# First tile's second MLP directly behind its first, activations in PSUM, and a clamp from PSUM

**Trace summary.** How to read it: one execution, slowest core, us unless ns; L and a number is a source line. 1 busy time by engine, 2 the same in 40 slices (tenths; PEclk the granted TensorE clock), 3 DMA queues, 4 the chain that set the end, 5 groups by cost and what they waited for, 6 DMA issues and landing times.

```text
span 1204.3 us, 15887 instructions
## 1 busy us (share of the span) xinstructions
PE 1188.3 (99%) x5266; PEld 978.9 (81%) x5266; DVE 1042.4 (87%) x1747; ACT 791.8 (66%) x1427; POOL 3.0 (0%) x9
## 2 busy tenths in 40 slices
PE   8989999999999999999999999999999999999998
PEld 7868888788888888888888888888888888888877
DVE  8999898897989989898898988979899898977765
ACT  5876666666666666667666666666666666667654
POOL 1000000000000000000000000000000000000000
PEclk9999999999999999999999999999999999999999
DMA  7320102011010101101011020110101010000001
GB/s 219 111 62 9 42 14 50 8 18 39 14 50 13 43 8 19 46 15 50 3 20 42 14 51 9 18 38 16 49 14 47 4 20 8 14 14 6 8 1 27
DMA packets 112422, 37.74 MB, mean 31 GB/s; under 512 B 101338, under 2 KB 107990, under 8 KB 112340
## 3 DMA queue, kind: packets, MB, share of 16 engines
q1 hardware_dynamic: 112196, 36.54, 12.7%
q10 hardware_dynamic: 144, 0.20, 0.0%
HBM read 24.89 MB, written 6.29 MB: 26 GB/s over the span
## 4 chain that ended last, share of the span: by engine, by line
DVE 59%; PE 20%; ACT 14%; issue 6%; DMA 0%; ACTq 0%; DVEq 0%
DVE act_lo L794 16%; DVE act_full L805 11%; PE hidden L426 10%; DVE act_full L822 9%; ACT act_hi L598 7%; DVE mixed L713 5%; DVE product L708 5%; DVE curve L802 4%; ACT curve L617 3%; PE sum_main L460 2%; PE sum_tail L461 2%; PE sum_tail L458 2%; PE sum_main L456 2%; PE sum_main L457 2%; ACT curve L610 1%
## 5 line engine op out<-in xcount | busy, mean ns | idle before, releaser
L598 ACT ACTIVATE act_hi<-act_full 128x512 fp32r<-128x512 f32 x512 | 323.2, 632 | 353.2 <-DVE act_full L805 246.1
L794 DVE TENSOR_TENSOR act_lo<-act_full,act_hi 128x512 fp32r<-128x512 f32 x512 | 349.6, 687 | 116.8 <-ACT act_hi L598 112.9
L426 PE MATMUL hidden<-in_hi,up_hi 128*128 128x512 f32 x512 | 201.0, 393 | 8.3 <-issue 4.7
L460 PE MATMUL sum_main<-act_lo,down_hi 128*128 128x512 f32 x511 | 200.7, 393 | 2.4 <-DVE act_lo L794 1.3
L426 PE MATMUL hidden<-in_tail,up_tail_hi 128*128 128x512 f32 x512 | 199.9, 390 | 0.2 <-DVE in_tail L733 0.2
L426 PE MATMUL hidden<-in_lo,up_hi 128*128 128x512 f32 x512 | 199.9, 390 | 0.0
L426 PE MATMUL hidden<-in_hi,up_lo 128*128 128x512 f32 x512 | 199.8, 390 | 0.0
L426 PE MATMUL hidden<-in_tail,up_tail_lo 128*128 128x512 f32 x512 | 199.6, 390 | 0.0
L456 PE MATMUL sum_main<-act_hi,down_hi 128*128 128x512 f32 x511 | 199.3, 390 | 0.0
L458 PE MATMUL sum_tail<-act_hi,down_tail 128*128 128x512 f32 x511 | 199.3, 390 | 0.0
L457 PE MATMUL sum_main<-act_hi,down_lo 128*128 128x512 f32 x511 | 199.3, 390 | 0.0
(11 more groups left out here) (97 smaller groups left out, 1049.8 us busy)
## 6 DMA issues: line engine op xcount, KB each, us to landing
x_win<-in_x SPq DMA_DIRECT2D x14, 960.0 KB
out<-raw_up SPq DMA_DIRECT2D x360, 16.0 KB, 1.5
in_lo<-result SPq DMA_DIRECT2D x224, 16.0 KB, 1.8
raw_down<-in_moe_w_out SPq DMA_DIRECT2D x8, 384.0 KB, 4.4
raw_up<-in_moe_w_in SPq DMA_DIRECT2D x8, 256.0 KB, 3.2
raw_up_tail<-in_moe_w_in SPq DMA_DIRECT2D x16, 128.0 KB, 4.0
logits<-in_weight_gen SPq DMA_DIRECT2D x16, 112.0 KB, 2.2
end_main<-result SPq DMA_DIRECT2D x112, 16.0 KB, 1.8
```

The costliest lines, as they stand in the source:

```text
L426: last = nc.tensor.matmul(bank[:, :], w[m][:, c * P:(c + 1) * P], v[m][b][:, :], start=k == 0, stop=k == 4)
L460: nc.tensor.matmul(main[:, :], down_hi[m][:, c, :], lo[:, :], start=False, stop=final)
L598: nc.scalar.activation(act_hi[q % 4][:, :], act_full[q % 2][:, :], ACT.Copy).then_inc(act_hi_ready, 1)
L794: nc.vector.tensor_tensor(act_lo[q % 4][:, :], act_full[q % 2][:, :], act_hi[q % 4][:, :].bitcast(FP32), ALU.subtract).then_inc(act_lo_rea ...
```

**Timings so far.**

- median of 3 runs: 1207.29 us (1206.45 to 1207.63)
- the profiled execution: 1206.13 us, span 1204.3 us
- TensorE busy: 1188.3 us (99%), granted clock 0.999
- VectorE busy: 1042.4 us (87%)
- ScalarE busy: 791.8 us (66%)
- GpSimd busy: 3.0 us

**Reference program.**

```python
# depthwise mixing: softmax over 7 taps, per position and head
w = exp(w - max(w)); w = w / (sum(w) + 1e-9)
out[b,s,h,:] = sum_k w[b,s,h,k] * x_pad[b, s+k, h, :]      # 8192 positions x 192
# first MLP, 192 -> 2048 -> 192
h = x @ w_in
g = where(h >= 1, h, where(h <= -1, 0.0, (h + 1) ** 2 / 4))
x = g @ w_out
# second MLP, 192 -> 2048 -> 192
h = x @ w_in2
g = h - tanh(h)
out = g @ w_out2
```

**Patch.** Three things are done together. The order of the first halves becomes first, first, second (tile 0), first, first (tile 1), second (tile 0); behind the second half all down passes of tile 0 are done at once (drain) and the second MLP's input is made there. In every half of the first MLP VectorE clamps h to [-1, 1] straight from PSUM and ScalarE squares 0.5c + 0.5, without a relu. The activation (max, or h - tanh) is written back over h in its PSUM bank, and hi and lo are made from there, so that the bank is free for TensorE only once lo is made. With this go: GpSimd makes the lo parts of the weights, the softmax's probabilities have two buffers and a counter apart from that of the mixing, and the logits and the window of a tile are loaded on separate waits.

```diff
 
 
         curve = [sb(f"curve{i}", [P, TOK]) for i in range(2)]
-        act_full = [sb(f"act_full{i}", [P, TOK]) for i in range(2)]
         act_hi = [sb(f"act_hi{i}", [P, TOK], FP32R) for i in range(4)]
         act_lo = [sb(f"act_lo{i}", [P, TOK], FP32R) for i in range(4)]
 
...
             Half(FIRST, Tile(0, 0), 0, 0, sums=SECOND, new_weights=True,
-                 attention=attend(TILE1, SOFTMAX[2:], (0, 0, 0, 0)) + attend(TILE1, PRODUCTS, range(1, 8)),
-                 turn=TILE1, turn_products=tuple(zip((4, 5, 6, 7), PRODUCTS)),
...
-                 turn=TILE1, turn_at=(3, 4), turn_products=tuple(zip((0, 1, 2), PRODUCTS[4:])),
-                 attention=attend(TILE2, SOFTMAX, (2, 3, 6, 6, 7, 7), exp=5),
-                 splits=((0, 3, 1), (1, 3, 2), (2, 3, 3), (4, 4, 0), (5, 4, 1), (6, 4, 2), (7, 4, 3))),
-            Half(FIRST, TILE1, 0, 2 * HC, mid=Tile(0, 0), mid_sums=SECOND,
-                 attention=attend(TILE2, MIXING[0:2], (6, 7)),
-                 splits=((0, 5, 0), (1, 5, 1), (3, 5, 2), (7, 5, 3))),
-            Half(SECOND, Tile(0, 0), 0, 3 * HC, new_weights=True,
-                 attention=attend(TILE2, MIXING[2:10], range(8)),
-                 splits=tuple((q, 6 + q // PARTS, q % PARTS) for q in range(2 * PARTS))),
-            Half(FIRST, TILE1, 1, 4 * HC, flip=TILE2, flip_at=2,
-                 attention=attend(TILE2, MIXING[10:], (0, 1, 2)) + attend(TILE3, SOFTMAX, (3, 4, 6, 6, 7, 7), exp=5)),
-            Half(SECOND, Tile(0, 0), 1, 5 * HC, new_weights=True, mid=TILE1, turn=TILE2, turn_at=(2, 3),
-                 attention=attend(TILE3, MIXING[:2], (0, 1))),
+                 attention=attend(TILE1, SOFTMAX, (2, 3, 5, 5, 6, 6), exp=4),
+                 splits=((0, 1, 2), (1, 1, 3), (2, 2, 0), (3, 2, 1), (5, 2, 2), (6, 2, 3), (7, 3, 0))),
+            Half(FIRST, Tile(0, 0), 1, HC, sums=SECOND, new_weights=True, drain=True,
+                 last_products=PRODUCTS[:3],
+                 attention=attend(TILE2, SOFTMAX, (0, 1, 3, 3, 4, 4), exp=2) + attend(TILE1, PRODUCTS[:3], (5, 6, 7)),
+                 splits=((0, 3, 1), (1, 3, 2), (2, 3, 3), (3, 4, 0), (4, 4, 1), (5, 4, 2), (6, 4, 3))),
+            Half(SECOND, Tile(0, 0), 0, 2 * HC, new_weights=True,
+                 turn=TILE1, turn_at=(5, 6), turn_products=tuple(zip((1, 2, 3, 4), PRODUCTS[3:])),
+                 attention=attend(TILE1, PRODUCTS[3:], (0, 1, 2, 3)),
+                 splits=((0, 5, 0), (0, 5, 1), (1, 5, 2), (2, 5, 3))),
+            Half(FIRST, TILE1, 0, 3 * HC,
+                 attention=attend(TILE2, MIXING[:8], range(8)),
+                 splits=((0, 6, 0), (1, 6, 1), (2, 6, 2), (3, 6, 3), (4, 7, 0), (5, 7, 1), (6, 7, 2), (7, 7, 3))),
+            Half(FIRST, TILE1, 1, 4 * HC, flip=TILE2, flip_at=5,
+                 attention=attend(TILE2, MIXING[8:], range(5)) + attend(TILE3, SOFTMAX[:2], (6, 7))),
+            Half(SECOND, Tile(0, 0), 1, 5 * HC, new_weights=True, mid=TILE1, turn=TILE2, turn_at=(5, 6),
+                 attention=attend(TILE3, SOFTMAX[2:], (1, 1, 2, 2), exp=0) + attend(TILE3, MIXING[:2], (3, 4))),
         ]
         for c in range(1, TILES - 1):
             HALVES += body(c)
         HALVES += [Half(SECOND, tile_of(TILES - 1), h, 2 * CH * TILES - CH + h * HC, sums=FIRST,
                         end=(tile_of(TILES - 2), None)[h]) for h in range(2)]
+        curves = 0
+        for half in HALVES:
+            if not half.direct:
+                half.c0, curves = curves, curves + HC
...
+            for at, (lo, raw, hi) in enumerate(((up_lo, raw_up, up_hi), (up_tail_lo, raw_up_tail, up_tail_hi))):
+                pool.wait_ge(weights_hi, at + 1)
+                nc.gpsimd.tensor_tensor(lo[0][:, 0:P], raw[0][:, 0:P], hi[0][:, 0:P].bitcast(FP32),
+                                        ALU.subtract).then_inc(first_lo, 1)
+            for piece in range(2 * PIECES):
+                m, c, i = piece // PIECES, piece % PIECES, piece % 2
+                skip = P if piece == 0 else 0
+                cols, chunks = slice(c * PF + skip, (c + 1) * PF), slice(c * PC, (c + 1) * PC)
+                for part, (lo, raw, hi) in enumerate((
+                    (up_lo[m][:, cols], raw_up[i][:, skip:PF], up_hi[m][:, cols]),
+                    (up_tail_lo[m][:, cols], raw_up_tail[i][:, skip:PF], up_tail_hi[m][:, cols]),
+                    (down_lo[m][:, chunks, :], raw_down[i][:, :, 0:P], down_hi[m][:, chunks, :]),
+                    (down_tail[m][:, chunks, TAIL:P], raw_down[i][:, :, P:D], down_tail[m][:, chunks, 0:TAIL]),
+                )):
+                    pool.wait_ge(weights_hi, piece * PARTS + part + 1)
+                    nc.gpsimd.tensor_tensor(lo, raw, hi.bitcast(FP32), ALU.subtract).then_inc(weights_lo, 1)
+
 
...
                     pe.wait_ge(x_hi_ready, ph.s * 2 + 1)
                 if ph.h == 0 and q == 0 and m == SECOND:
-                    pe.wait_ge(mid_ready, ph.s + 1)
+                    pe.wait_ge(mid_hi_ready, ph.s + 1)
                 if n >= 4:
-                    pe.wait_ge(act_ready, n - 3)
+                    pe.wait_ge(act_lo_ready, n - 3)
                 bank, c = hidden[q % 4], ph.h * HC + q
                 passes = ((up_hi, in_hi), (up_lo, in_hi), (up_hi, in_lo), (up_tail_hi, in_tail), (up_tail_lo, in_tail))
                 for k, (w, v) in enumerate(passes):
                     if ph.h == 0 and q == 0 and m == FIRST and k in (2, 3):
                         pe.wait_ge(x_lo_ready, ph.s * 2 + k - 1)
+                    if ph.h == 0 and q == 0 and m == SECOND and k in (2, 3):
+                        pe.wait_ge((mid_lo_ready, mid_ready)[k - 2], ph.s + 1)
                     last = nc.tensor.matmul(bank[:, :], w[m][:, c * P:(c + 1) * P], v[m][b][:, :],
                                             start=k == 0, stop=k == 4)
                 last.then_inc(hidden_ready, 1)
...
-                    elif before is not None:
+                    elif before is not None and not before.drain:
                         down(before, HC - LAG + q)
                     for slot, step in ph.turn_products:
                         if slot == q:
                             turn_product(ph.turn.s, step)
+                if ph.drain:
+                    for q in range(HC - LAG, HC):
+                        down(ph, q)
+                    for step in ph.last_products:
+                        turn_product(TILE1.s, step)
 
             pe.wait_ge(identity_ready, 1)
...
+                nc.scalar.activation(act_hi[q % 4][:, :], hidden[q % 4][:, :], ACT.Copy).then_inc(act_hi_ready, 1)
 
             def run(ph, before):
                 for q in range(HC):
                     n, c, h = ph.n0 + q, curve[q % 2], hidden[q % 4]
-                    act.wait_ge(hidden_ready, n + 1)
-                    if n >= 2:
-                        act.wait_ge(act_ready, n - 1)
-                    if ph.kind == FIRST:
-
-                        nc.scalar.activation(c[:, :], h[:, :], ACT.Relu, bias=0.5, scale=0.5).then_inc(curve_ready, 1)
+                    if q == 0 and before is not None and before.kind == FIRST and not before.drain:
+                        if ph.kind == FIRST:
+                            hi(before, HC - 1)
+                    if ph.direct:
+                        if q > 0:
+                            hi(ph, q - 1)
+                        act.wait_ge(clamp_ready, ph.l0 + q + 1)
+                        nc.scalar.activation(c[:, :], c[:, :], ACT.Square, bias=0.5, scale=0.5).then_inc(square_ready, 1)
                     else:
-                        nc.scalar.activation(c[:, :], h[:, :], ACT.Tanh).then_inc(curve_ready, 1)
-                    if ph.kind == FIRST and q > 0:
-                        hi(ph, q - 1)
-                    if q == 0 and before is not None and before.kind == FIRST:
-                        hi(before, HC - 1)
-                    if ph.kind == FIRST:
-                        act.wait_ge(clamp_ready, ph.l0 + q + 1)
-                        nc.scalar.activation(c[:, :], c[:, :], ACT.Square).then_inc(square_ready, 1)
-                    else:
-                        hi(ph, q)
+                        act.wait_ge(hidden_ready, n + 1)
+                        if n >= 2:
+                            act.wait_ge(act_ready, n - 1)
+                        if ph.kind == FIRST:
...
                             split_part(piece, part)
+                if ph.drain:
+                    hi(ph, HC - 1)
+                    for step in MID_ORDER:
...
             def lo(ph, q):
                 dve.wait_ge(act_hi_ready, ph.n0 + q + 1)
-                nc.vector.tensor_tensor(act_lo[q % 4][:, :], act_full[q % 2][:, :], act_hi[q % 4][:, :].bitcast(FP32),
+                nc.vector.tensor_tensor(act_lo[q % 4][:, :], hidden[q % 4][:, :], act_hi[q % 4][:, :].bitcast(FP32),
                                         ALU.subtract).then_inc(act_lo_ready, 1)
...
             def run(ph, before):
                 for q in range(HC):
```

(137 more changed lines are left out.)

50 lines of the change are left out of this document (28 added, 22 removed).

**Predicted.** The prediction took TensorE to set the steady pace at 72.3 us per tile, VectorE close behind. From 1207.3 us, +11 for the steady part's excess and -1 for the start gave about 1217 us, range 1200 to 1237.

**After the run.** Run time went up by 5.1%.

The kernel after takes 1268.45 us (median of 4 runs, 1267.81 to 1269.26) against 1207.46 us before, a ratio of 1.0507 with a 95% interval of 1.0489 to 1.0525: 61 us slower. The span of the profiled execution is 1266.3 us, with a mean granted clock of 0.995.

The account below looks back on a forecast made before the run.

Parts of the forecast that it names:

- What bounds the kernel: Steady part: TensorE sets the pace at 72.3 us per tile; VectorE close behind, 63.9 us busy plus 7.1 us waits.
- The clamp's duration: First MLP, VectorE: clamp reading PSUM takes 0.69 us instead of 419 ns, +4.3 us per tile.
- The sum with it, 75.3 us if all waits stay: VectorE's tile cycle: 68.2 us of work plus all 7.1 us of waits, 3 us above TensorE.
- in the first MLP the longer clamp hides the rounding, so I expect an excess of some 0.8 us: VectorE's tile cycle: waits for ScalarE's rounding partly hidden, leaving some 0.8 us excess; over 14 cycles +11 us.
- losing the relu wins nothing: First MLP, ScalarE: dropping the relu gains nothing, since ScalarE was waiting for VectorE.
- the prediction's other side, 1202 us: Steady part costs nothing, only the hole at the start shrinks, by 5 us; chance of faster 0.25.
- The late release of the bank: PSUM bank released only after lo: takes 1.8 us off the slack.
- The start, put at -1 us: Start: old holes of 5.7 us in all replaced by new ones priced at 5 us, -1 us net.

**Why the prediction was wrong: right about the clamp's price, wrong that it would be hidden, silent on the order of the work.**

The prediction was 1217 us with a range of 1200 to 1237; measured were 1268.45 us. The main cause is that VectorE, not TensorE, now sets the cycle of a tile: 76.9 us, against the 74.4 us that TensorE's 320 matmuls take in the changed kernel (72.5 us before). Two parts of the change make it so. The clamp from PSUM, added alone to the kernel before, brought it to 1247.6 us (+40), and cutting that clamp to half its columns, which gives it nearly its old duration (412 ns), brought it to 1201.3 us. The other part is that VectorE now makes lo ahead of the slot's extra work: moving that work back ahead of lo took the changed kernel from 1268.5 to 1244.0 us (-24.5), with a cycle of 75.2 us.

- **What bounds the kernel.** The prediction said that TensorE sets the pace with 72.3 us per tile, and that VectorE is close behind with 63.9 us of work and 7.1 us of waits for ScalarE's rounding. That TensorE sets most of the pace was right: with the clamp cut to half its columns the cycle is 72.6 us. But VectorE was closer than this. The cycle of the kernel before is 73.0 us, of which TensorE waits 0.4 us for lo. In it VectorE is busy for 64.6 us and idle for 8.4 us, 6.5 us of that ahead of lo and most of the rest ahead of max, the clamp and h - tanh.
- **The clamp's duration.** It was put at 0.69 us for an input in PSUM, against 419 ns from SBUF, and measured 678 ns. This term was right. The sum with it, 75.3 us if all waits stay, met the cycle of 75.3 us measured with the clamp and the activations in PSUM but the old order and start, and that was partly luck: the parts were 68.3 us busy, 5.6 us idle ahead of lo (not 7.1) and 1.4 us of other idle time, which the sum had left out. The Trainium skill, page "VectorE: DVE Perf Modes", section "Mode 2×_2P — use both read ports for one tensor", says that a one-input fp32 operation gets its double rate by reading a single tensor through both SBUF ports, and that PSUM has one. The 419 and 678 ns of this case agree. The new clamp also has two comparisons where the old one has one; no run has two of them on SBUF.
- **The step that failed: "in the first MLP the longer clamp hides the rounding, so I expect an excess of some 0.8 us".** To come from 75.3 to 73.1 us, 2.2 us per tile had to vanish into those waits. In the steady cycle of the kernel before, the first MLP has only 0.96 us of idle time ahead of lo; the other 5.6 us are in the second MLP, which has no clamp. With the clamp, the activations in PSUM and the old order, 0.7 us of the 0.96 did vanish (0.23 left). In first-MLP slots with a mixing step nothing was left to hide: the slot before ran from max to max in 2.40 us without idle time between clamp and max, and the clamp made it 2.66 us. So the cycle rose by 2.3 us over before, which is 2.8 us over TensorE's 72.5 and not 0.8. Over the 12 cycles from the 61st to the 449th chunk that is 27 us of the 35 that this kernel lost; the rest was lost earlier.
- **The place of the extra work was not priced at all.** The new code has VectorE's lo ahead of softmax, mixing and transposes. Before, the clamp and a mixing step of 0.86 us ran while ScalarE rounded (0.61 us). In the changed kernel VectorE has only the clamp for that time, and the mixing step comes behind, so the slot is 2.83 instead of 2.66 us and the cycle 76.9 instead of 75.2 us. The idle time ahead of lo in the first MLP is back at 0.99 us per tile. Adding up the durations of instructions cannot show this, since none got longer: of the 1.7 us, 0.8 us are idle time and 0.9 us are busy time, with less overlap from one instruction to the next.
- **ScalarE.** It was said that losing the relu wins nothing. That holds while VectorE is the limit. With the half-width clamp and no relu the kernel was 5.5 us faster than before, at 1201.3 us. That this is near the prediction's other side, 1202 us, is a coincidence: 1202 was to come from a smaller hole at the start, and this kernel has the old start and gained in the steady part.
- **The late release of the bank.** The prediction counted it as 1.8 us less slack. With the activations in PSUM and the late release, but the old clamp, the kernel was 4 us faster than before (1203.7 us). TensorE's wait of 0.4 us per tile is gone, and the rounding reads PSUM in 599 instead of 632 ns; a shorter rounding would explain it, but no run separates the two. The clamp and the activations in PSUM together (1242.6 us) were 5 us faster than the clamp alone, so the late release cost nothing with the long clamp either.
- **The start, put at -1 us.** The two runs that compare starts both have the clamp and the activations in PSUM and the extra work ahead of lo. With the new start the 45th chunk begins at 128.6 us, with the old one at 132.7 us, 4.1 us in favour of the new one. By the 61st chunk this is lost: 173.3 against 172.7 us. The holes were not removed but moved. In the changed kernel TensorE waits for the last activations of the first tile (48 to 55 us), twice for products of the mixing (64 and 68 us) and once for the second tile's input (84 us), and the granted clock was 0.51 from 52 to 56 us and 0.64 from 56 to 60 us. In the 49th chunk it waits for the third tile's input remainders, two matmuls starting 3.00 and 3.40 us after the ones before them (2.25 and 3.40 us with the extra work ahead of lo). The prediction had no term for this last hole. In the total the new start wins nothing: 1244.0 us against 1242.6 us with the old one. Of their spans' difference of 3.1 us, 3.2 us lie behind the 449th chunk, where the slower matmuls described below count for part of it. Against the kernel before, whose 61st chunk starts at 163.2 us, both are some 10 us late. Most of that comes with the clamp and not with the order of the halves: with the clamp alone and the old start the 61st chunk starts at 172.0 us, and with that clamp cut to half its columns at 162.8 us.

What stays open is which of the early pieces (order of the halves, GpSimd's weight remainders, separate loads) does what within these few microseconds; they were not run apart.

**What to carry to other kernels.**

When two engines are within some per cent of each other, add up the follower's cycle as a chain, with its structural waits, slot by slot, and not as busy time: here 0.26 us in every second chunk of an engine that was busy 87% of the time cost 40 us. Independent work belongs between the instruction whose result another engine must process and the one that needs the answer; moved behind the answer it costs its part of the wait each time. When the order of a start is changed, measure behind the last piece that was moved: here a gain of 4.1 us at the 45th chunk was gone at the 61st. A slower pace on an engine that is not the limit looks like half of the loss in a comparison of two traces and is worth almost nothing: ask which engine sets the cycle before adding up intervals.

**What the runs showed of the hardware.**

- The interval between back-to-back 128x512 matmuls depends on where the operands lie in SBUF. With the inputs and activations moved by the second probabilities buffer (+896 bytes per partition for the inputs, -3200 for hi and lo) it was 232.5 ns for all ten passes of a chunk alike; in the same program at the old addresses it was 226.6 ns, at a granted clock of 1.00 in both. The program at the old addresses was run once. Which operand or which address property does it was not tried. It cost nothing in the steady part and 4 us in all: 2.9 us up to the 61st chunk and 2.1 us behind the 449th, less 0.8 us between them.
- VectorE's max with an input and the output in one PSUM bank (693 ns) and its subtraction from PSUM (687 ns) take as long as with SBUF (687 ns); only the one-input clamp lost, from 419 to 678 ns, where its second comparison was added as well.
- ScalarE's copy of 128x512 from PSUM took 599 ns, from SBUF 632 ns.
- GpSimd's subtraction of 128x512 took 1.33 to 1.42 us, where VectorE takes 0.69 us; 40 us of such work in the first 110 us left VectorE's instructions at their durations (from 20 to 56 us, where part of it runs, lo took 692 ns, against 693 ns in the kernel before):

```profile
L432 POOL TENSOR_TENSOR down_lo<-raw_down,down_hi 128x512 fp32r<-128x512 f32 x8 | 11.3, 1415 | 8.2 <-ACT down_hi L577 8.2
```
